# The first two pairs of an attention stage: other engines, another order, and weights in four parts

**Trace summary.** One profiled execution on the slowest core, in us unless ns is written; L12 is line 12 of the kernel. 1 busy time (PEld: TensorE's weight loads), 2 busy tenths in 40 slices (PEclk: granted clock), 3 DMA queues, 4 the chain that ended last, 5 costly groups with the idle time before them and its releaser, 6 DMA issues.

```text
span 780.5 us, 15636 instructions
## 1 busy us (share of the span) xinstructions
PE 739.0 (95%) x4955; PEld 641.8 (82%) x4956; DVE 473.8 (61%) x1058; ACT 357.6 (46%) x783; POOL 204.1 (26%) x377
## 2 busy tenths in 40 slices
PE   4699999999999999999999978999999999999993
PEld 3598888888889989989989968788888888888772
DVE  7689999988547536536535575846555564545221
ACT  2478778777534235235235224543425334252120
POOL 4268888755710000000000002021121212112122
PEclk9999999999999999999999986999999999999997
DMA  7733334332000001001001068544535444311110
GB/s 166 230 77 88 72 81 95 68 79 67 17 16 1 2 0 62 0 0 60 0 0 61 1 224 323 214 145 149 188 118 209 153 177 164 120 43 41 33 45 20
DMA packets 80925, 70.44 MB, mean 90 GB/s; under 512 B 61352, under 2 KB 61352, under 8 KB 80842
## 3 DMA queue, kind: packets, MB, share of 16 engines
q1 hardware_dynamic: 76874, 58.52, 24.3%
q0 software_dynamic: 4000, 11.28, 4.2%
HBM read 59.72 MB, written 11.90 MB: 92 GB/s over the span
## 4 chain that ended last, share of the span: by engine, by line
PE 89%; DVE 4%; DMA 2%; SPq 2%; issue 1%; ACT 1%; POOL 0%; POOLq 0%; DVEq 0%; ACTq 0%
PE sbank L455 25%; PE sbank L1907 11%; PE sbank L1909 11%; PE sbank L1908 11%; PE tbank L885 5%; PE sbank L914 3%; PE sbank L915 3%; PE obank L958 3%; PE obank L885 3%; PE sbank L445 2%; PE obank L964 2%; PE tbank L1892 1%; PE tbank L1932 1%; PE obank L1932 1%; PE obank L1624 1%
## 5 line engine op out<-in xcount | busy, mean ns | idle before, releaser
L1699 POOL DMA_INDIRECT out_dram<-y,sid x22 | 22.3, 1012 | 211.3 <-DVE y L1868 211.3
L1907 PE MATMUL sbank<-w_high,xsT_h 128*128 x184 | 74.7, 406 | 2.2 <-DVE xsT_l L1828 1.7
L1394 DVE TENSOR_TENSOR w_low<-w_low,w_high (+1 forms) x64 | 74.0, 1221 | 0.4 <-ACT w_high L1768 0.3
L1690 POOL DMA_INDIRECT xs<-x_dram,slots x3 | 4.2, 1387 | 262.7 <-DVE slots L1571 257.8
L689 ACT ACTIVATE probs<-sbank,nmax 128x128 f32<-128x128 f32 (+3 forms) x128 | 67.5, 534 | 11.1 <-DVE nmax L791 10.6
L1909 PE MATMUL sbank<-w_low,xsT_h 128*128 x184 | 72.1, 392 | 0.0
L1908 PE MATMUL sbank<-w_high,xsT_l 128*128 x184 | 72.0, 391 | 0.0
L1907 PE MATMUL sbank<-w_high,hidT_h 128*128 x176 | 71.0, 404 | 0.2
L1768 ACT CAST w_high<-w_low (+1 forms) x64 | 62.3, 1052 | 16.7 <-SPq L1647 16.7
L914 PE MATMUL sbank<-k,q 128*128 128x256 f32 (+1 forms) x192 | 69.0, 371 | 0.8 <-ACT probs L689 0.8
L1909 PE MATMUL sbank<-w_low,hidT_h 128*128 x176 | 68.9, 392 | 0.0
(11 more groups left out here) (278 smaller groups left out, 1988.7 us busy)
## 6 DMA issues: line engine op xcount, KB each, us to landing
w_low<-in_moe_w_dram SPq DMA_DIRECT2D x16, 2048.0 KB, 13.9
k_raw<-in_k_dram SPq DMA_DIRECT2D x32, 128.0 KB, 2.6
q_raw<-in_q_dram SPq DMA_DIRECT2D x32, 128.0 KB, 2.6
v_raw<-in_v_dram SPq DMA_DIRECT2D x32, 128.0 KB, 2.4
x_dram<-x SPq DMA_DIRECT2D x4, 1024.0 KB, 4.4
win_raw<-in_moe_w_in_dram SPq DMA_DIRECT2D x1, 2048.0 KB, 8.1
wsg_raw<-in_moe_w_sg_dram SPq DMA_DIRECT2D x1, 1152.0 KB, 6.0
wout_raw<-in_moe_w_out_dram SPq DMA_DIRECT2D x1, 1024.0 KB, 10.6
```

Source lines behind the costliest of these rows:

```text
L1394: nc.vector.tensor_sub(w, w.bitcast(F32), piece(w_high, high_place, i).bitcast(F32)).then_inc(wlow_done, 1)
L1907: nc.tensor.matmul(dst, xh, wh, start=first, stop=False)
```

**Starting point.**

| | before |
|---|---|
| median of 3 runs | 784.36 us (783.81 to 786.03) |
| profiled execution, its own time | 782.21 us |
| its span | 780.5 us |
| mean granted TensorE clock | 0.983 |
| PE busy | 739.0 us (95%) |
| DVE busy | 473.8 us (61%) |
| ACT busy | 357.6 us (46%) |
| POOL busy | 204.1 us (26%) |
| chain that ended last | PE 89%, DVE 4%, DMA 2%, SPq 2% |

**Computes.**

```python
# stage 1: causal attention with a decay; q, k, v: (4, 8, 576, 64), s: (4, 8, 576)
cum = np.cumsum(np.maximum(s, 0.0), axis=-1)
bias = -(cum[:, :, :, None] - cum[:, :, None, :])
scores = scale * q @ k^T + np.minimum(bias, 0.0)        # causal positions only
attn = softmax(scores) ; x = attn @ v                   # -> (4, 576, 512)
# stage 2: h = gelu(x @ w_in); u, v = halves of h; v_n = layernorm(v) * g_ln
v_s = np.einsum('ts,bsd->btd', w_sg, v_n) + b_sg[None, :, None]
x = x + (u * v_s) @ w_out
# stage 3: each token to one of 8 experts, relu(x @ w1[e]) @ w2[e], times its gate
```

**Patch.** The clears of both sets move from VectorE to GpSimd; one identity that nothing used goes. SyncE and ScalarE each issue half of pair 0's loads, and ScalarE pair 1's. Pair 0's four ramp rows are copied from SBUF to SBUF before the ramp is stored to DRAM. Step 0 is written out ahead of the loop: q, k and tails are turned, then three blocks of w_sg; the fourth and fifth are turned inside step 1, the third to fifth through another pair of banks. Two of pair 0's copies move from GpSimd to ScalarE. w_in and w_out come in four parts, in steps 1 to 4, and the small weights in step 3.

```diff
 sync:
             sp.dma_start(s_rows[:, :], sf).then_inc(s_in, 16)
-            load_kq(0)
+            load_kq(sp, 0, (0,))
+            load_kq_tail(sp, 0, TOP, kf)
             (w_sg, two loads)
-            load_kq(1)
-            (gcol, wgate: three small loads)
+            sp.wait_ge(consts, 1)
             sp.wait_ge(aug_built, 6)
+            pass_aug(k2[1][AUG_ROWS[1], :], 1, 0, slice(0, S))       # SBUF to SBUF, three more for q2
             (three stores of aug to DRAM)
-            sp.wait_ge(aug_stored, 48)
-            sp.wait_ge(consts, 2)
-            load_aug(0)
             sp.wait_ge(k2_copied, 1)
-            load_aug_k(0)
+            sp.dma_start(k2[0][AUG_ROWS[0], :].bitcast(F32), aug[0:1, 0, :, :]).then_inc(aug_k_in[0], 16)
             sp.wait_ge(late_sets, 4)
             load_v(0)
-            sp.dma_start(win_raw[:, :, :], ...).then_inc(w_in_landed, 16)
-            sp.dma_start(wout_raw[:, :, :], ...).then_inc(w_out_landed, 16)
+            sp.wait_ge(aug_stored, 48)
             sp.wait_ge(consts, 3)
             for m in range(1, PAIRS):
...
                     sp.wait_ge(k_turned, m)
+                    sp.wait_ge(tails_turned, m)
...
                 load_v(m)
+                if 1 <= m <= 4:
+                    load_weights(m - 1)          # win_raw[:, m-1, :], wout_raw[:, m-1, :]
+                if m == 3:
+                    load_small()
 gpsimd:
+            clear_set(0)                         # q2, q1 and k2 of pair 0: was on vector
+            nc.gpsimd.memset(wsg_l[:, FULL, :].bitcast(F32), 0.0).then_inc(consts, 1)
...
+            clear_set(2)                         # the same of pair 1: was on vector
...
+                    if m == 0:
+                        pool.wait_ge(tails_low, 1)
                     copy_k(k2[c + 1], BOTTOM, k2[c], BOTTOM).then_inc(k2_copied, 1)
                     copy_k(k1[c + 1], TOP, k1[c], BOTTOM).then_inc(k1_copied, 1)
-                    copy_q(m, 0).then_inc(q_copied, 1)
-                    copy_k(k1[c + 1], BOTTOM, k1[c], BOTTOM).then_inc(k1_copied, 1)
+                    if m:
+                        (those two)
 scalar:
+            load_kq(act, 0, (1,))
+            load_kq_tail(act, 0, BOTTOM, qf)
+            load_kq(act, 1)
+            load_kq_tail(act, 1, TOP, kf)
+            load_kq_tail(act, 1, BOTTOM, qf)
+            split_q(0)
+            split_k(0)
+            split_tails(0)
+            (pair 0's two copies)
+            for j in range(3):
+                wsg_high(j)
+            act.wait_ge(aug_stored, 48)
-            for g in range(PAIRS + 2):
+            for g in range(1, PAIRS + 2):        # wsg_high(3), wsg_high(4) inside g == 1
 vector:
-            (clears of q2, q1, k2 of pair 0 and of wsg_l)
             (aug)
+            low_q(0, 0)
+            low_q(0, 1)
+            low_k(0)
+            low_tails(0)
+            for j in range(3):
+                wsg_low(j)
+            dve.wait_ge(aug_stored, 48)
-            for g in range(PAIRS + 3):
+            for g in range(1, PAIRS + 3):        # wsg_low(3), wsg_low(4) inside g == 1
...
-                if g == 0:
-                    (five wsg_low, a copy of wsg_h, clears of pair 1's set)
 tensor:
-            pe.wait_ge(pool_own, 6)
-            for g in range(PAIRS + 3):
+            pe.wait_ge(pool_own, 4)
+            turn_q(0)
+            turn_k(0)
+            turn_tails(0)
+            for j in range(3):
+                turn_wsg(j)                      # j < 2 in sbank, from 2 on in tbank
+            for g in range(1, PAIRS + 3):
...
+                    if a == 0:
+                        pe.wait_ge(low_done, 2)
                     scores(0, 0, a)
                     scores(0, 1, a)
...
                     scores(0, 2, a)
                     scores(0, 3, a)
+                if g == 1:
+                    turn_wsg(3)
...
                     turn_k(g)
+                if g == 1:
+                    turn_wsg(4)
...
                     if a:
                         pe.wait_ge(recip_tail, a)
+                    else:
+                        pe.wait_ge(low_done, ST)
                     turn_probs(0, 1, a)
...
-                if g == 0:
-                    (five turns of w_sg, then a wait for low_done of all five)
```

More of the change, by code:

```diff
@@ L64, in moe_block @@
         ident = sb("ident", [P, P], F32)
-        ident_bf = sb("ident_bf", [P, P], BF16)
         mask_bf = sb("mask_bf", [P, P], BF16)
@@ L252, in moe_block @@
         s_in = sem("s_in")
-        w_in_landed = sem("w_in_landed")
-        w_out_landed = sem("w_out_landed")
+        weights_in = [sem(f"weights_in{k}") for k in range(4)]
         w_sg_landed = sem("w_sg_landed")
@@ L418, in shares_under, with wsg_bank @@
             return 0 if end <= raw else min(SHARES, -(-(end - raw) // (KT * FF2 // SHARES)))
+        def wsg_bank(j):
+            return wide_of[j] if j < 2 else tbank[:, :, :].rearrange("p a n -> p (a n)")
         def stand_alone(eng):
@@ L485, in yous, with load_kq, load_kq_tail @@
                               slice(P * m, P * (m + 1)), halves[n // KT]).then_inc(vu_mm, 1)
+        def load_kq(eng, m, heads=(0, 1)):
+            b = m % 2
+            for u in heads:
+                for raw, src in ((k_raw, kf), (q_raw, qf)):
+                    eng.dma_start(raw[b][:, 0:FULL, u, :],
+                                  src[2 * m + u, 0:FULL * P, :].rearrange("(t p) d -> p t d", p=P)).then_inc(kq_in[b], 16)
+        def load_kq_tail(eng, m, rows, src):
+            b = m % 2
+            eng.dma_start(k_raw[b][rows, FULL, :, :],
+                          src[2 * m:2 * m + 2, FULL * P:S, :].rearrange("u p d -> p u d")).then_inc(kq_in[b], 16)
         @block.sync
         def _(sp):
[L489 to L498, removed]
             def load_v(m):
@@ L517, in load_aug_k, with pass_aug, load_weights, load_small @@
                              aug_k_dram[2 * m, :, :]).then_inc(aug_k_in[m % 2], 16)
+            def pass_aug(dst, head, side, cols):
+                sp.dma_start(dst.bitcast(F32), aug[head:head + 1, side, :, cols]).then_inc(aug_in[0], 16)
+            def load_weights(k):
+                sp.dma_start(win_raw[:, k, :], w_in[k * P:(k + 1) * P, :]).then_inc(weights_in[k], 16)
+                sp.dma_start(wout_raw[:, k, :], w_out[k * P:(k + 1) * P, :]).then_inc(weights_in[k], 16)
+            def load_small():
+                with nc.allow_non_contiguous_dma("small"):
+                    sp.dma_start(gcol[:, :], g_ln.rearrange("(k p) -> p k", p=P)).then_inc(misc_in, 16)
+                    sp.dma_start(wgate[:, :, 0:E], w_gate.rearrange("(k p) e -> p k e", p=P)).then_inc(misc_in, 16)
+                    sp.dma_start(wgate[:, :, E:E + 1], w_local.rearrange("(k p) e -> p k e", p=P)).then_inc(misc_in, 16)
             sp.dma_start(s_rows[:, :], sf).then_inc(s_in, 16)
-            load_kq(0)
+            load_kq(sp, 0, (0,))
+            load_kq_tail(sp, 0, TOP, kf)
             sp.dma_start(wsg_raw[:, 0:FULL, :],
@@ L523, in _ @@
             sp.dma_start(wsg_raw[0:LAST, FULL, :], w_sg[FULL * P:S, :]).then_inc(w_sg_landed, 16)
-            load_kq(1)
[L525 to L528, removed]
+            sp.wait_ge(consts, 1)
             sp.wait_ge(aug_built, 6)
+            pass_aug(k2[1][AUG_ROWS[1], :], 1, 0, slice(0, S))
+            pass_aug(q2[0][AUG_ROWS[0], Q_ALL[0]], 0, 1, slice(0, S))
+            pass_aug(q2[1][AUG_ROWS[1], Q_TAIL[1]], 1, 1, TAIL)
+            pass_aug(q2[1][AUG_ROWS[1], Q_MAIN[1]], 1, 1, MAIN)
             sp.dma_start(aug_k_dram, aug[:, 0, :, :]).then_inc(aug_stored, 16)
@@ L532, in _ @@
             sp.dma_start(aug_q_dram[:, :, BOTH_TAIL[1]], aug[:, 1, :, TAIL]).then_inc(aug_stored, 16)
-            sp.wait_ge(aug_stored, 48)
-            sp.wait_ge(consts, 2)
-            load_aug(0)
             sp.wait_ge(k2_copied, 1)
-            load_aug_k(0)
+            sp.dma_start(k2[0][AUG_ROWS[0], :].bitcast(F32), aug[0:1, 0, :, :]).then_inc(aug_k_in[0], 16)
             sp.wait_ge(late_sets, 4)
             load_v(0)
-            sp.dma_start(win_raw[:, :, :], w_in.rearrange("(k p) n -> p k n", p=P)).then_inc(w_in_landed, 16)
-            sp.dma_start(wout_raw[:, :, :], w_out.rearrange("(k p) n -> p k n", p=P)).then_inc(w_out_landed, 16)
+            sp.wait_ge(aug_stored, 48)
             sp.wait_ge(consts, 3)
@@ L548, in _ @@
                     sp.wait_ge(k_turned, m)
-                    load_kq(m + 1)
+                    sp.wait_ge(tails_turned, m)
+                    load_kq(sp, m + 1)
+                    load_kq_tail(sp, m + 1, TOP, kf)
+                    load_kq_tail(sp, m + 1, BOTTOM, qf)
                 sp.wait_ge(k2_copied, m + 1)
@@ L560, in identity, with clear_set @@
                                    pattern=[[-1, P]], channel_multiplier=1).then_inc(pool_own, 1)
+            def clear_set(first):
+                for u in range(2):
+                    nc.gpsimd.memset(q2[first + u][:, :].bitcast(F32), 0.0)
```

(81 more changed lines are left out.)

**Forecast.** TensorE was taken to bound the steady part, so an earlier start would reach the end: 17.2 + 7.3 + 2.5 = 27.0 us instead of 35.5, gain 8.5, taken as 8.0. Predicted 776.4 us, range 773.0 to 780.5.

**After the run.** The edit hardly moved the run time (-0.27%).

The changed kernel takes 782.91 us (780.04 to 785.23, 20 runs) against 784.9 us of the kernel before (783.36 to 786.99, 20 runs beside them). The ratio is 0.9973 with a 95% interval of 0.9964 to 0.9983: it is faster, by about 2 us and not by the 8 us forecast, and the time lies above the range of 773.0 to 780.5 us.

The account below looks back on a forecast made before the run.

Parts of the forecast that it names:

- All of the gain at the start reaches the end: Steady part: TensorE bounds it, so the whole earlier start of pair 2's q turn, 8.5 us, reaches the end.
- its strongest way to the other side: ScalarE's nine issues stall and weight parts delay loads of pairs 2 to 5; start given back, time near 787 us.
- 0.03 for slower: Whole kernel: chance that the change makes it slower; faster had 0.92, same 0.05.
- TensorE starts one pair every 11.2 us: Steady part: TensorE bounds the kernel, one pair every 11.2 us, read from 35.51 to 46.70 us.
- Pair 0's low halves of q at about 9 us: Start, VectorE: clears on GpSimd and s first bring them from 9.79 to about 9 us, gain about 1.
- First row maximum at 17 us: Start, pair 0: from 25.09 to about 17 us with fewer spatial turns and no clears ahead, gain 8 in all.
- the ramp no longer going through DRAM: Start, ahead of pair 0's first row maximum: one reason given for about 17 us, with no size of its own.
- From there 9.8 us to pair 2's q turn: After the first row maximum: 7.3 us to the last scores' end, plus 2.5 us for two remaining spatial turns.
- Pair 2's load, issued near 15 us: Before pair 2's q turn: no weights ahead of the load, so the 3.1 us wait (32.38 to 35.51) should vanish.
- Pair 2's q turn at 27.0 us: End of the start: 17.2 + 7.3 + 2.5 = 27.0 us instead of 35.5, gain 8.5, taken as 8.0.

Follow-up runs that it names:

- three executions with the same start: The changed kernel (782.91 us), and it with weights issued behind q and k (778.5 us) or 1/16 of the weight parts' bytes in the old place (781.3 us).
- the four other kernels: Weights behind q and k 778.5 us; 1/16 of bytes in old place 781.3; pair 1 on SyncE, weights behind 779.12; weight parts alone on kernel before 786.51.

**Why the forecast of 8 us became 2 us.**

The main cause is the order of SyncE's queue. The change issues each weight part, and in one step the small weights, behind a pair's v and ahead of the next pair's q and k. V waits for TensorE, and in the kernel before the q and k loads behind it landed with about 1 us to spare, in one pair with none. With 1.0 us more of issues ahead of them in a step, and 3.2 us (58.05 to 61.22) in the step with the small weights, they landed late: TensorE waited 3.6 us for loads, and the lead of 5.5 us at pair 2's q turn had shrunk to 0.6 us at pair 7's. With the weights issued behind q and k, and nothing else changed, the stretch between these two turns took 57.5 us and not 61.7 (56.9 before), TensorE waited for no load, and the kernel took 778.5 us, 0.84% below before, where the change as it stands gives 0.27%.

Point by point:

- All of the gain at the start reaches the end, since TensorE bounds the steady part. This step failed. 4.8 of 5.5 us were given back in the five pairs behind: 4.2 by the queue, 0.6 in the first of the five. The forecast had named it as its strongest way to the other side, that the weight parts delay the loads of pairs 2 to 5, but put it at 0.03 for slower and at nothing in the sum. The delay came; it did not make the kernel slower than before, but it took most of the gain, and so it was a term of the sum and not a tail.
- TensorE starts one pair every 11.2 us. Nearly right for the kernel before: 11.0 us for the first of the five, 11.4 on average (56.9 us for five pairs). But SyncE's round of loads was just as long, with about 1 us to spare or none. The profile of before showed it, had the time from v's issue to the next q turn been added up.
- Pair 0's low halves of q at about 9 us, limited by the nine issues on ScalarE. They came at 12.07, 9.36 and 9.70 us in three executions with the same start, and the first copy ahead of them at 11.44, 8.72 and 9.07 us, since one of the nine issues took 4.07, 1.55 and 1.95 us. The Trainium skill, on the page "DMA: Bandwidth & Descriptors", section "Issuing engines are not separate DMA queues", says that loads from several engines share the same 16 DMA engines, and that a second issuing engine only saves sequencer time. The runs here fit this: given back to SyncE, the same load stalled there for 3.35 us, and the kernel took 779.1 us, no less than with it on ScalarE (778.5).
- First row maximum at 17 us, a gain of 8. It came at 21.12, 18.82 and 19.55 us, a gain of 4.0 to 6.3. The terms that the forecast priced add up to 6.0 (1 for the low halves, 1.4 for each of two turns of w_sg, 2.2 for the clears); the other 2 us rested on the ramp no longer going through DRAM, and no row shows VectorE waiting for the ramp ahead of that maximum. The last two w_sg blocks took 2.3 us (18.71 to 20.97 us), not 2.8, and without the clears VectorE could have taken pair 1's q only 0.9 us earlier, since ScalarE's copy of it ended at 22.75 us and VectorE took it at 23.65.
- From there 9.8 us to pair 2's q turn: 7.3 to the end of the scores and 2.5 for the two w_sg turns. It took 8.9, 9.4 and 8.9 us, and this agreement is luck. The scores of before do not end at 32.38 us but at 33.82, 1.4 us later. Against this, TensorE ran faster in the kernels after: its score matmuls of 288 columns start every 0.13 us there and every 0.24 us before, about twice the rate, though the profile gives the granted clock as 1.00 in both stretches. The weight parts alone on the old start show what this is worth: with the first row maximum at 25.09 us as before, the last score matmul starts 1.7 us earlier. The kernel before, then that one:

```profile
33.14 0.44 PE L914 MATMUL sbank<-k,q 128*128 128x288 f32 x1
33.38 0.44 PE L915 MATMUL sbank<-k,q 128*128 128x288 f32 x1
35.51 0.66 PE L885 MATMUL obank<-ident,q_raw 128*128 128x128 f32 x4 [1.69 <-DMA k_raw<-in_q_dram]
```

```profile
31.52 0.30 PE L920 MATMUL sbank<-k,q 128*128 128x288 f32 x1
31.65 0.30 PE L921 MATMUL sbank<-k,q 128*128 128x288 f32 x1
31.79 0.60 PE L891 MATMUL obank<-ident,q_raw 128*128 128x128 f32 x4
```

- Pair 2's load, issued near 15 us, no longer waits behind 3 MB of weights, and a wait of 3.1 us is gone. Its issues began at 20.95 us (18.23 and 18.57 in the other two), and the wait is gone. But it was 1.69 us and not 3.1: the rest of that time went into scores. With the weight parts alone on the old start the turn came 3.7 us earlier, about half by the wait and half by the faster matmuls.
- Pair 2's q turn at 27.0 us. It came at 30.04, 28.17 and 28.41 us: a gain of 5.5 to 7.3 us and not 8.5, and part of it by the faster matmuls, which the forecast did not count. Why TensorE reached this rate earlier was not tested.
- A term not counted: the first round behind the start takes 11.7 us and not 11.0 in every kernel with the new start. There TensorE waits 1.5 us for ScalarE's exponentials, and 0.6 us stay lost. The chain that ended last, of the kernel after, leads from the moved w_sg turn through VectorE, GpSimd and ScalarE to this wait:

```profile
27.55 0.65 DVE wsg_l L888
...
28.70 0.70 DVE k L834
...
30.91 0.67 POOL q L618
...
32.26 0.73 ACT probs L726 x2
...
33.04 0.66 PE tbank L941 x4
```

So the w_sg turns put into step 1 are the likely price; no run takes them out.

With the weights issued behind q and k the kernel gains 6.7 us of the 8.0 forecast. So the size of the start's gain was nearly right, though by errors that partly cancel, and the reading of the steady part was not.

**What to carry to other kernels.**

When a queue issues in order and one of its transfers waits for an engine, add up the issues from that transfer to the next one that the engine needs, and compare with the round: here that slack was about 1 us at most, and the moved weights needed nothing from those places. Put transfers that nobody waits for behind the ones that somebody does. A transfer cut into parts pays its issues again in every part, also where it moves few bytes.

**What the runs showed of the hardware.**

Moved clears are not free for the engine that got rid of them. VectorE's clamp of s took 0.38 us before, and 1.34 us here, where GpSimd's clears run beside it; GpSimd's small copy beside VectorE's scan took 0.23 us before and 1.37 us here. The timeline of the kernel after:

```profile
3.23 0.57 POOL L588 MEMSET k<- 64x576 f32 x1
3.29 1.34 DVE L801 TENSOR_SCALAR s_rows<-s_rows 32x576 f32<-32x576 f32 x1
...
3.75 0.57 POOL L598 MEMSET wsg_l<- 128x576 f32 x1
...
4.66 1.35 DVE L803 TENSOR_TENSOR_SCAN cum<-s_rows 32x576 f32<-32x576 f32 x1
4.67 1.37 POOL L603 COPY fold<-ident 64x64 f32<-64x64 f32 x1
```

The Trainium skill, on the page "SBUF — State Buffer", section "SBUF: two separate sides", describes a pair of ports that VectorE and GpSimd share and that one of them holds for a whole instruction. These rows agree with it; here it cost about 1 us, not on the path of the measured outcome.

An issue can take nearly seven times its usual time: the same tail load, for which SyncE mostly needs 0.61 us, took 4.07, 1.55 and 1.95 us on ScalarE in three executions with identical code ahead of it.

The rest of the difference between the two profiled spans, 2.2 us from pair 7 on, falls where the granted clock drops between two stages. Stretches of 5 and 10 us, with busy us of each engine, granted clock, DMA share and GB/s, of the kernel before and of the one after:

```profile
480.00:485.00 5.00, 3.98 (x30) 3.51 (x28) 1.19 (x2) 0.74 (x2) 0.88 (x1) 0.90 0.58 210
485.00:490.00 5.00, 3.69 (x16) 3.07 (x17) 4.67 (x5) 0.90 (x2) 0.95 (x1) 1.00 0.85 291
```

```profile
480.00:485.00 5.00, 3.63 (x32) 3.16 (x30) 2.15 (x2) 0.96 (x2) 1.77 (x1) 1.00 0.47 152
485.00:490.00 5.00, 4.04 (x11) 3.22 (x12) 4.98 (x5) 0.00 (x0) 0.94 (x1) 0.66 0.85 306
```

Before, the clock is back at its full level (1.00 of 2.4 GHz) from 485 us; after, it is low once more, at 0.66 on average. In the profiled executions of the four other kernels it also lies below 1.00 between 485 and 490 us (0.65 to 0.96). The mean clock goes from 0.977 to 0.985 within the twenty runs of the kernel after, and its fastest run has the highest; so the clock differs by execution. What makes it fall there a second time, and whether the change plays a part in it, is open.
